# Order of block products and output shares in the second MLP of a fused FFT and two-MLP kernel

**Trace summary.** How to read it: one execution, slowest core, us unless ns; L and a number is a source line. 1 busy time by engine, 2 the same in 40 slices (tenths; PEclk the granted TensorE clock), 3 DMA queues, 4 the chain that set the end, 5 groups by cost and what they waited for, 6 DMA issues and landing times.

```text
span 952.0 us, 11634 instructions
## 1 busy us (share of the span) xinstructions
PE 937.4 (98%) x4028; PEld 759.0 (80%) x4028; DVE 560.8 (59%) x835; ACT 584.6 (61%) x1004; POOL 650.2 (68%) x591
## 2 busy tenths in 40 slices
PE   7999989999999999999999999999999999999998
PEld 3578878888688888888788888888888888888886
DVE  5899899888398898897432442343334324333322
ACT  4576656767376676676566556556555555655554
POOL 4688879878298798778678557546645755665543
PEclk9999999999999999999999999999999999999999
DMA  8511100100310100200300200110020011001001
GB/s 282 180 61 42 44 1 1 44 25 0 75 58 23 54 23 12 98 1 1 118 14 1 87 1 1 43 44 1 1 87 1 0 44 44 1 1 44 0 1 44
DMA packets 25009, 38.19 MB, mean 40 GB/s; under 512 B 6537, under 2 KB 20233, under 8 KB 24196
## 3 DMA queue, kind: packets, MB, share of 16 engines
q1 hardware_dynamic: 24950, 37.44, 11.9%
HBM read 25.07 MB, written 12.35 MB: 39 GB/s over the span
## 4 chain that ended last, share of the span: by engine, by line
PE 86%; issue 0%; DVE 0%
PE PS L503 28%; PE PS L504 28%; PE PS L505 28%; PE PS L484 2%; DVE y L1002 0%; DVE eo L948 0%
## 5 line engine op out<-in xcount | busy, mean ns | idle before, releaser
L1323 POOL TENSOR_TENSOR g_lo<-h,g_hi 128x502 fp32r<-128x502 f32 x192 | 247.2, 1288 | 196.9 <-ACT g_hi L862 193.2
L1313 POOL TENSOR_TENSOR g_lo<-h,g_hi 128x502 fp32r<-128x502 f32 x192 | 251.1, 1331 | 79.5 <-ACT g_hi L829 78.8
L503 PE MATMUL PS<-g_lo,wo_hi 128*128 128x502 f32 x768 | 299.6, 390 | 1.4 <-issue 1.4
L504 PE MATMUL PS<-g_hi,wo_lo 128*128 128x502 f32 x768 | 298.9, 389 | 0.0
L505 PE MATMUL PS<-g_hi,wo_hi 128*128 128x502 f32 x768 | 297.6, 388 | 0.0
L824 ACT ACTIVATE PS<-h,slope 128x502 f32<-128x502 f32 x192 | 123.5, 675 | 81.1 <-DVE h L1053 81.0
L503 PEld LDWEIGHTS PS<-g_lo,wo_hi 128*128 128x128 f32 x768 | 144.6, 188 | 32.6 <-issue 2.1
L505 PEld LDWEIGHTS PS<-g_hi,wo_hi 128*128 128x128 f32 x768 | 144.6, 188 | 30.5
L504 PEld LDWEIGHTS PS<-g_hi,wo_lo 128*128 128x128 f32 x768 | 144.4, 188 | 29.3
L848 ACT ACTIVATE h<-h 128x502 f32<-128x502 f32 x144 | 89.2, 620 | 108.0 <-DVE h L1085 103.9
L862 ACT ACTIVATE g_hi<-h 128x502 fp32r<-128x502 f32 x192 | 119.9, 625 | 54.6 <-PE PS L505 45.5
(11 more groups left out here) (127 smaller groups left out, 1170.3 us busy)
## 6 DMA issues: line engine op xcount, KB each, us to landing
x_scratch<-y SPq DMA_DIRECT2D x12, 502.0 KB, 2.6
out_dram<-y SPq DMA_DIRECT2D x12, 502.0 KB, 3.4
xin<-xfold_dram SPq DMA_DIRECT2D x4, 1032.0 KB, 7.9
stage<-w_out_dram SPq DMA_DIRECT2D x16, 256.0 KB, 2.8
w_raw<-w_in_dram SPq DMA_DIRECT2D x8, 256.0 KB, 7.5
xin<-xfold_dram SPq DMA_DIRECT2D x2, 975.6 KB
trig_sb<-trig_dram SPq DMA_DIRECT2D x2, 754.0 KB, 14.3
x_even_raw<-x_scratch SPq DMA_DIRECT2D x3, 502.0 KB, 3.4
```

Source lines behind the costliest of these rows:

```text
L503: nc.tensor.matmul(dst, a_hi, b_lo, start=first, stop=False, skip_group_check=more)
L504: nc.tensor.matmul(dst, a_lo, b_hi, start=False, stop=False, skip_group_check=more)
L1313: nc.gpsimd.tensor_tensor(g_lo[:, i, s, :], h[:, i, s, :], g_hi[:, i, s, :].bitcast(F32), ALU.subtract).then_inc(lo1_done, 1)
L1323: nc.gpsimd.tensor_tensor(g_lo[:, i, s, :], h[:, i, s, :], g_hi[:, i, s, :].bitcast(F32), ALU.subtract).then_inc(lo2_done, 1)
```

**Starting point.**

- time, median of 3 runs: 951.15 us (950.83 to 951.2)
- the profiled execution's own time: 953.78 us
- its span in the trace: 952.0 us
- PE busy: 937.4 us (98%), 4028 matmuls
- ACT, DVE, GpSimd busy: 584.6, 560.8, 650.2 us
- granted TensorE clock: 0.998 of full
- chain that ended last, share of PE: 86%

**Task.**

```python
X = np.fft.fft(np.fft.fft(x, axis=1), axis=2).real     # x: 2 x 3008 x 256
x = X.reshape(6016, 256)
h = x @ w_in1;  g = np.maximum(h, 0) + alpha * np.minimum(h, 0);  x = g @ w_out1
h = x @ w_in2;  g = h / (1 + np.exp(-h));                       out = g @ w_out2
# w_in: 256 x 2048, w_out: 2048 x 256, all float32
```

**Modification.** In each pair but the very first, PE gets all seven block products in a row, and then the four shares of the pair before. Before, the first two shares stood between the fourth and the fifth product. The waits of each product and share are as they were, and nothing on the other engines is changed.

```diff
                         for n in range(4, 7):
                             product(c, p, n)
                         continue
-                    for n in range(4):
+                    for n in range(7):
                         product(c, p, n)
                     share(*before, 0, True, False)
                     share(*before, 1, True, False)
-                    for n in range(4, 7):
-                        product(c, p, n)
                     share(*before, 2, False, True)
                     share(*before, 3, False, True)
```

**Estimate beforehand.** The second stage was taken as bound by PE, so reordering could only make waits: 951.15 + 7.9 (15 x 0.41 + 5 x 0.35) + 1.1 = 960.2 us, range 955.5 to 964.

**Effect.** The kernel now needs 1.2% more time.

The kernel after takes 962.17 us (median of 4 runs, 961.37 to 965.37) against 951.16 us before (950.83 to 951.2): 11.0 us or 1.2% slower, ratio 1.0116 with a 95% interval of 1.0099 to 1.0133.

What follows compares the result with a forecast made beforehand.

Steps and rivals of the forecast that it cites:

- Nothing to win on PE: Second stage: matmuls already run back to back on PE, 0.685 us per unit; only part of one 0.94 us wait could be won.
- Which pairs wait: Sixth product waits for u4 in three pairs of each of five chunks (0.33 us) and five second pairs (0.27 us).
- The splits' part: Fifteen pairs where ACT splits two blocks of the next chunk before the copy: 0.41 us lost each.
- The mis-sized term: At each wait for u4, 0.08 us more was estimated for the release, the restart and the seventh product.
- The first chunk's second pair: Seventh product waits for DVE until 465.50; with eight units it ends at 471.67, against 470.52 before: 1.1 us lost.
- The way to no loss: ACT reaches the copy a third of a microsecond earlier, its SiLUs lying earlier; time stays 951.5 us; chance of same 0.07.
- Shares have slack: Shares on PE have more slack than before, and the last ones do not move; no loss was put on them.

**Why the prediction was right, and where it was too small.**

The prediction was 960.2 us, 9.05 us more than before; 962.17 us were measured, 11.0 us more. The main cause is the one it named. With all seven block products in a row, the sixth product wants PSUM bank BV 3.4 us after the start of its pair. DVE has by then not finished u4, the addition that reads BV, in 21 of the 47 changed pairs (in the pairs with two splits u4 ends at 3.75 us), since u4 builds on the copy of the first product, and that copy waits on ACT behind other work. The proof is a kernel with the new order on PE and that other work (the splits of the next chunk's blocks and the evacuation of y) put behind the copy on ACT: it took 950.97 us, where the kernel before took 950.99 us on the same chip.

- **Nothing to win on PE.** Right. It held that PE already ran back to back. The units of three matmuls came one on another every 0.685 us before, and the only wait, 0.94 us in the first chunk's second pair, was replaced by waits of 1.38 and 0.47 us.
- **Which pairs wait.** Right: those where u4 would end after the sixth product is wanted. They are the fourth, fifth and sixth pair of five chunks, where two splits stand ahead of the copy, the second pair of the five later chunks, where the evacuation of y does, and the first chunk's second pair. Pairs with one split or none were said to have slack and had it: u4 ends 0.18 us before the sixth product starts with one split, and 0.40 us with none. A kernel with the new order only in the 26 pairs without a wait took 950.58 us, the same as before within its interval.
- **The splits' part.** The prediction had 15 x 0.41 = 6.2 us for the pairs with two splits; the distances between pairs in the trace show 7.6 us. With the splits alone put behind the copy the kernel took 955.33 us, 6.8 us less than the 962.17 us with the change alone, and its second stage was 7.8 us shorter in the trace.
- **The mis-sized term.** At each wait the prediction added 0.08 us for the release of PE, its restart and the seventh product, an estimate that no row stood behind. This is the step that was off. In the fourth chunk's fourth pair, PE could have begun at 730.79 + 3.42 = 734.21 us, u4 ended at 734.54: a wait of 0.33 us, exactly as forecast. PE began 0.06 us after that, and the following matmul came 0.33 instead of 0.23 us later; so release and restart are 0.06 + 0.10 = 0.16 us. Within the seventh product another 0.01 to 0.03 us is lost. The term is thus 0.17 to 0.20 us, over twice the estimate. Against that stands 0.02 us that the new order gives back here (pairs like it without a wait take 10.26 us, and took 10.28 us before). In all, a pair with two splits lost 0.48 us where it took 10.28 us before, as this one, and 0.53 us in the first, third and fifth chunk, where it took 10.23 us. A pair with the evacuation of y lost 0.43 us on the mean where 0.35 us was forecast. Over the twenty pairs it comes to 9.8 us, not 7.9 us.
- **The first chunk's second pair.** 1.1 us forecast, 1.2 us measured, but the wait stood elsewhere. The prediction had the seventh product wait for the sum it needs, which ends 6.35 us after the start of the pair. In the trace the fifth product waits 1.38 us for the copy and the sixth 0.47 us for u4; the seventh starts at 6.48 us, 0.12 us after that sum, and shows no wait. The size comes out alike because u2, u4 and the sum begin 0.71 to 0.72 us apart on DVE, about the pace of PE's products (0.685 us). With the evacuation of y behind the copy as well, the first two pairs take 22.00 us instead of 22.94 us, against 21.74 us before.
- **The way to no loss** was that ACT would reach the copy a third of a microsecond sooner. It did not: the high part ahead of the splits began 0.20 us after the pair's first matmul both before (726.94 against 726.74) and after (730.99 against 730.79), because it waits for the same last share (the wait that the row ends with). Before:

```profile
726.94 0.62 ACT L862 ACTIVATE g_hi<-h 128x502 fp32r<-128x502 f32 x1 [0.21 <-PE PS L505]
```

- **Shares have slack.** The shares are PE's matmuls of the second product for the pair before, which now stand behind all seven block products. Right: no share waits after the change in any pair.

A rival cause would be that the first two shares, now three block products later, hold the blocks they read and slow ACT and GpSimd. The kernel with the new order and ACT reordered rules it out: its shares are as late as those of the change, and it lost nothing.

**What to carry to other kernels.**

When an engine that is never idle gets its work in another order, take for each moved instruction the time at which it is now wanted, and follow what it waits for back through the in-order queues of the other engines, including work that has nothing to do with it (here a split and an evacuation ahead of a copy). Slack of 2.4 to 2.5 us at the sixth product of 20 pairs had hidden that queue; a shift of 2.7 to 2.8 us uncovered it. The repair is on the engine that feeds, not on the one that waits: put the instruction that others wait for ahead of work with a late deadline. Here it only took the loss back (950.97 us, against 950.99 us for the kernel before). The Trainium skill, "Perfetto Trace Analysis", Optimization Strategy, gives this course: find the gaps on the busiest engine, find what ends them, and make those dependencies start sooner. These runs agree: 962.17 us with the splits and the evacuation ahead of the copy in ACT's queue, 950.97 us with them behind it.

**What was not expected of the hardware.**

A short wait cost TensorE more than the wait itself in this kernel. With DVE's u4 0.33 us late in the fourth chunk's fourth pair, 0.48 us was lost: 0.06 us to the start, and 0.10 us since the matmul after it came at 0.33 instead of 0.23 us. All 22 waits of this kind in the trace after show a start 0.05 to 0.06 us after the end of the instruction waited for, and that longer distance to the next matmul, 0.33 or 0.34 us. Its cause stays open. The idle time that the profile writes at the row (0.22 us) is less than half the loss, because ends of matmuls are modelled; distances between starts give it.
